# Loading the second layer's weight products two pieces at a time, into a ring of four pairs

## The diff under test

Two pieces that follow one another are kept side by side in DRAM, and one transfer of 512 KB brings both, with 4 KB in a row for each of the 128 partitions. The ring has four places of two pieces (eight pieces), where it had nine of one. A place is refilled once both of its pieces are done, and TensorE waits for the whole pair ahead of each of its two pieces.

```diff
-    NSLOT = 9
+    NSLOT = 4
...
-    w_products = nc.dram_tensor("w_products", (NWQ, P, 2 * KH * P), F32).ap()
+    w_products = nc.dram_tensor("w_products", (NWQ // 2, P, 2, 2 * KH * P), F32).ap()
...
-            w_ring = sb(ctx, "w_ring", [P, NSLOT, 2, KH, P], F32R)
+            w_ring = sb(ctx, "w_ring", [P, NSLOT, 2, 2, KH, P], F32R)
...
+        def pair_number(w):
+
+            return w // NM // 2 * NM + w % NM
...
-                    sp.dma_start(w_products[m], w_new[:, m % NNEW].rearrange("p a k f -> p (a k f)").bitcast(F32)
+                    sp.dma_start(w_products[pair_number(m), :, m // NM % 2], w_new[:, m % NNEW].rearrange("p a k f -> p (a k f)").bitcast(F32)
                                  ).then_inc(w_stored[m % NNEW], 16)
...
-            def load_w(m):
-
-                if m >= NSLOT:
-                    sp.wait_ge(m_done, m - NSLOT + 1)
-                elif (m + 1) * KH * P <= NR * S:
+            def load_w(t):
+
+                if t >= NSLOT:
+                    sp.wait_ge(m_done, 2 * (t - NSLOT + 1))
+                elif (t + 1) * 2 * KH * P <= NR * S:
                     sp.wait_ge(h_done, (NT1 - 2) * FC)
                 else:
                     sp.wait_ge(h_done, NT1 * FC)
-                wait_stored(sp, w_number(*pieces[m]))
-                sp.dma_start(w_ring[:, m % NSLOT].rearrange("p a k f -> p (a k f)").bitcast(F32),
-                             w_products[w_number(*pieces[m])]).then_inc(w_in[m % NSLOT], 16)
+                for a in range(2):
+                    wait_stored(sp, w_number(*pieces[2 * t + a]))
+                sp.dma_start(w_ring[:, t % NSLOT].rearrange("p b a k f -> p b (a k f)").bitcast(F32),
+                             w_products[pair_number(w_number(*pieces[2 * t]))]).then_inc(w_in[t % NSLOT], 16)
...
-            for m in range(NSLOT):
-                load_w(m)
-            for m in range(NSLOT, NW):
-                load_w(m)
-                u, product, part, a = pieces[m - NSLOT]
+            for t in range(NSLOT):
+                load_w(t)
+            for t in range(NSLOT, NW // 2):
+                load_w(t)
+                u, product, part, a = pieces[2 * (t - NSLOT)]
                 group = u // UG
-                if a == 0:
-                    continue
...
-                pe.wait_ge(w_in[m % NSLOT], 16 * (m // NSLOT + 1))
+                pe.wait_ge(w_in[m // 2 % NSLOT], 16 * (m // 2 // NSLOT + 1))
...
-                    w_hi, w_lo = w_ring[:, m % NSLOT, 0, kc, :], w_ring[:, m % NSLOT, 1, kc, :]
+                    w_hi, w_lo = (w_ring[:, m // 2 % NSLOT, a, part, kc, :] for part in range(2))
```

## The computation

```python
x = attention(q, k, v, p)            # (4608, 512): softmax attention onto 32 packed rows, then back
h = x @ moe_w_in                     # layer 1, (512, 2048)
g = h * tanh(softplus(h))
x = g @ moe_w_out                    # (2048, 512)
h = x @ moe2_w_in                    # layer 2
g = h - tanh(h)
y = g @ moe2_w_out                   # all float32
```

## The kernel as it stood

| | |
|---|---|
| time, median of 3 runs | 1413.24 us (1411.36 to 1413.53) |
| the profiled execution: time, span | 1410.57 us, 1408.6 us |
| TensorE busy with matmuls | 1390.1 us (99%) |
| VectorE, ScalarE busy | 783.4 us, 732.0 us |
| loads into `w_ring` | 560 of 256 KB, from 680.9 us to 1399.1 us |
| share of TensorE in the chain that ended last | 97% |

### Profiler output for the unedited kernel

The page is one execution under the profiler, slowest core; times in us unless marked ns, Lnnn a source line. Parts: engine busy times, 40 slices in busy tenths (PEclk is TensorE's granted clock), DMA queues, the critical chain, the costliest instruction groups (busy, mean ns, idle before and its releaser), DMA issues.

```text
span 1408.6 us, 25549 instructions
## 1 busy us (share of the span) xinstructions
PE 1390.1 (99%) x9668; PEld 1226.1 (87%) x9668; DVE 783.4 (56%) x1189; ACT 732.0 (52%) x1372; POOL 132.9 (9%) x182
## 2 busy tenths in 40 slices
PE   5999999999999999999999999999999999999999
PEld 3899989899898998999988888888888888888899
DVE  5643352543525335363436596668855795668566
ACT  4656465664656656564544445444545454444453
POOL 0001321212222222222000000000000000000000
PEclk9999999999999999999999999999999999999999
DMA  7844654666546565333156777767776877677899
GB/s 268 293 155 154 195 195 136 222 190 214 197 142 236 155 219 182 119 135 122 48 176 194 253 209 235 198 206 255 219 212 193 264 212 225 194 223 208 273 376 326
DMA packets 194233, 289.79 MB, mean 206 GB/s; under 512 B 43840, under 2 KB 71232, under 8 KB 194112
## 3 DMA queue, kind: packets, MB, share of 16 engines
q1 hardware_dynamic: 194112, 288.16, 64.5%
HBM read 236.32 MB, written 51.77 MB: 205 GB/s over the span
## 4 chain that ended last, share of the span: by engine, by line
PE 97%; DMA 1%; DVE 1%; ACT 1%; issue 0%; SPq 0%; ACTq 0%; DVEq 0%
PE y_ps L760 9%; PE y_ps L758 9%; PE y_ps L759 9%; PE y_ps L809 9%; PE y_ps L810 9%; PE y_ps L808 9%; PE h_ps L808 7%; PE h_ps L810 7%; PE h_ps L809 7%; PE h_ps L741 6%; PE h_ps L743 5%; PE h_ps L742 5%; PE at_ps L664 2%; PE at_ps L622 1%; PE at_ps L600 1%; PE at_ps L644 1%
## 5 line engine op out<-in xcount | busy, mean ns | idle before, releaser
L1211 DVE TENSOR_TENSOR g_lo<-g_all,g_hi 128x288 fp32r<-128x288 f32 x256 | 122.2, 477 | 342.5 <-ACT g_hi L924 341.2
L758 PE MATMUL y_ps<-g_hi,w_out_hi 128*128 128x288 f32 x1024 | 302.0, 295 | 0.0
L760 PE MATMUL y_ps<-g_hi,w_out_lo 128*128 128x288 f32 x1024 | 301.6, 294 | 0.0
L759 PE MATMUL y_ps<-g_lo,w_out_hi 128*128 128x288 f32 x1024 | 301.4, 294 | 0.0
L918 ACT ACTIVATE g_all<-h_ps 128x288 f32<-128x288 f32 x256 | 105.9, 414 | 242.5 <-PE h_ps L743 241.7
L759 PEld LDWEIGHTS y_ps<-g_lo,w_out_hi 128*128 128x128 f32 x1024 | 192.1, 188 | 0.0
L758 PEld LDWEIGHTS y_ps<-g_hi,w_out_hi 128*128 128x128 f32 x1024 | 192.1, 188 | 0.0
L760 PEld LDWEIGHTS y_ps<-g_hi,w_out_lo 128*128 128x128 f32 x1024 | 192.1, 188 | 0.0
L741 PE MATMUL h_ps<-a_hi,up_hi 128*128 128x288 f32 x512 | 158.5, 310 | 5.2 <-DVE a_lo L1173 5.2
L743 PE MATMUL h_ps<-a_hi,up_lo 128*128 128x288 f32 x512 | 151.4, 296 | 0.0
L742 PE MATMUL h_ps<-a_lo,up_hi 128*128 128x288 f32 x512 | 151.2, 295 | 0.0
(11 more groups left out here) (132 smaller groups left out, 2635.4 us busy)
## 6 DMA issues: line engine op xcount, KB each, us to landing
w_ring<-w_products SPq DMA_DIRECT2D x560, 256.0 KB, 3.0
w_in_raw<-in_moe_w_in SPq DMA_DIRECT2D x32, 1024.0 KB, 5.3
w_products<-w_new SPq DMA_DIRECT2D x112, 256.0 KB, 2.2
v_nat<-in_v SPq DMA_DIRECT2D x16, 640.0 KB, 5.7
kT<-in_k SPq DMA_DIRECT2D x16, 576.0 KB, 4.9
qT<-in_q SPq DMA_DIRECT2D x16, 576.0 KB, 5.7
x_layer<-y_sb SPq DMA_DIRECT2D x64, 144.0 KB, 3.4
w_raw<-in_moe_w_out SPq DMA_DIRECT2D x16, 512.0 KB, 4.1
```

The source lines that it names most:

```text
L758: nc.tensor.matmul(y_ps[j][:, 0:HT], w_out_hi[:, c, js], gh, start=c == 0, stop=False)
L759: nc.tensor.matmul(y_ps[j][:, 0:HT], w_out_hi[:, c, js], gl, start=False, stop=False)
L760: last = nc.tensor.matmul(y_ps[j][:, 0:HT], w_out_lo[:, c, js], gh, start=False, stop=c == FC - 1)
L1211: nc.vector.tensor_tensor(g_lo1[:, n % 4, :], g_all1[:, n % 2, :], g_hi1[:, n % 4, :].bitcast(F32), ALU.subtract).then_inc(g_lo_ready, 1)
```

## Timing with the edit

Run time went up by 1.3%.

| | before | after |
|---|---|---|
| time, median of 4 runs | 1413.31 us (1411.36 to 1413.53) | 1431.72 us (1430.58 to 1433.0) |
| ratio, 95% interval | | 1.0133 (1.012 to 1.0147) |
| the profiled execution: span | 1408.6 us | 1428.7 us |
| DMA packets, of them under 512 B | 194233, 43840 | 153909, 39360 |

The change makes the kernel 18.4 us slower. The work is the same: 9668 matmuls in both. The packets fell by 40324. Of these, 280 x 128 = 35840 come from 4 KB packets in place of pairs of 2 KB, and 4480 are small ones, 16 for each of the 280 transfers saved (the last 4 are in another queue). The fewer packets bought no time.

The account below looks back on a forecast made before the run. The prediction took TensorE to bound the kernel where the change acts, in layer 2. It summed 1413.2 + 1.3 = 1414.5 us, expecting 1 to 2 us more stall at the last group's start, with a range of 1411.3 to 1421 us.

Parts of the forecast that it names:

- That TensorE bounds layer 2 and that the change gives back under 1 us: Layer 2: matmuls follow one another without a gap, so the change can give back only about 0.8 us.
- the prediction's 0.8 us: From 1320 to 1400 us: TensorE's whole wait for a piece of w before the change.
- The leads: Layer 2: lead falls from eight pieces to six, 10.8 to 8.1 us with 512 columns, 5.7 to 4.2 us with 256.
- The landing of a pair in the last group: Last group: 512 KB should land in about 3.8 us on a quiet queue, just covered by the lead once backlog is gone.
- few stalls, because a stall also drains the queue: Last group, after its start: few further stalls expected once the backlog is gone.
- The stalls at the start of the last group: Start of the last group: the backlog stalls TensorE for 1 to 2 us more.
- the 1.3 us that the sum set for the whole loss: Whole kernel: 1.3 us added to 1413.2 us, giving 1414.5 us, no change beyond 0.2%.
- The way to the other side: Last group: pairs keep landing after about 5 us, 0.7 us lost in each of 14 rounds, about 10 us, ending at 1423 us.
- Slower by over 0.2%: Whole kernel: outcome slower by over 0.2%, chance 0.28, against 0.67 for within 0.2% and 0.05 for faster.

## Afterwards

### Why the prediction was wrong

**The cause.** The change cost 18.4 us (1431.72 against 1413.31 us) because loads of w are asked for six pieces ahead of their use and not eight, and come by twos, so that TensorE waits until both pieces have landed. In the last group of layer 2, where a piece is used up in 0.72 us, six pieces are 4.3 us, and a load of 512 KB landed after 5.0 us (median). TensorE's weight loads waited 19.3 us in all for w, 16.7 us of it in the last group. With a fifth pair in the ring, so that the lead is eight pieces again and all else as in the change, the kernel took 1415.97 us. With seven single pieces in the ring, a lead of six and nothing in pairs, it took 1424.71 us, which is 11.2 us lost by the lead alone. The other 7 us come with the pairs. They are not the size of the transfers: with four pairs and the old transfers of 256 KB the kernel took 1434.07 us.

**That TensorE bounds layer 2 and that the change gives back under 1 us: right.** Before, its matmuls followed each other at 0.118 to 0.226 us. It waited 0.5 us for w; the prediction's 0.8 us added 0.5 us of the weight loads and 0.3 us of the matmuls, which are one and the same stall, seen in two queues. Halving the transfers and saving 40324 packets brought nothing, as no engine on the chain waited for them.

**The leads: right.** The prediction said that they fall from 10.8 to 8.1 us with 512 columns, and from 5.7 to 4.2 us with 256. With 512 columns that was enough almost everywhere: three stalls of 2.6 us together, in a stretch in which the median landing took 3.8 us and the slowest 8.8 us.

**The landing of a pair in the last group: this step failed.** The prediction took 512 KB to land in 3.8 us on a quiet queue, worked out between loads of 256 KB and 1024 KB elsewhere, and held that the last group would become as quiet after the first stalls: "few stalls, because a stall also drains the queue". Before the last group a pair did land after 3.8 us (median, 680 to 1326 us). The stalls at the start of the last group came as said, too: 1.8 us in 3 stalls up to 1340 us. But the queue never became quiet. From 1340 to 1400 us a pair landed after 5.0 us, and the weight loads waited another 10.1 us in 14 stalls. Up to the end about three pairs were on their way at once, an estimate: 298 GB/s x 5.0 us is 1.5 MB, and three pairs are 1.57 MB. A stall of TensorE does not empty the queue, since every pair that TensorE finishes asks for the next one at once. Fewer pieces on their way helped little: with nine, eight and seven single pieces in the ring, one landed after 4.7, 4.8 and 4.3 us in this stretch. The trace of before had the number that should have been used, 4.7 us for half the bytes; that a pair would land sooner there than a single piece did had no measurement behind it. So the 1.3 us that the sum set for the whole loss measured 18.4 us.

**The way to the other side was the right one, and too small.** It said: if a pair lands after 5 us, a round of four pairs lasts 5.0 + 1.4 = 6.4 us in place of 5.7 us, 10 us in all, 1423 us. The median landing was 5.0 us as it said. The round came out at 8 x 6 x 60/408 = 7.06 us. Two things were missing: a pair after a stall takes 1.73 us, not 1.44 us (the first matmul holds the next up for 0.38 us in place of 0.12 us), which makes 6.7 us, and landings spread from 4.0 to 6.5 us. TensorE waits for the late ones, which no early one makes good; that they make up the remaining 0.3 us is argued and was not measured by itself. Fourteen rounds at 7.06 - 5.76 = 1.30 us are 18 us; at least 16.7 us were counted in the last group, and up to 3.4 us ahead of it.

**The chances.** Slower by over 0.2% had 0.28, and the range ended at 1421 us, short even of the 1423 us of its own slower case. The lead of 4.2 us stood under the measured landing of 4.7 us in the same paragraph. That comparison alone spoke for a stall in every round, and should have made it the likeliest case; there were 14 stalls in the 60 us, which are 8.5 rounds.

### What to carry to other kernels

In a ring, compare the lead (places less the one in use, times the use of one) with the landing in the busiest stretch, under its own traffic, and not with the landing of a quiet queue or the median of the span. If the lead is shorter, a round of the ring lasts at least about a landing plus the use of one place, and the loss comes back round after round. Grouping pieces takes away lead twice: a place comes free only when the whole group is done, and the first piece of a group can't start until the whole group has landed. Eight pieces in four pairs cost 15.5 us more than eight pieces one by one (1431.72 against 1416.19 us). Of this 8.5 us are what a seventh in place of an eighth single piece costs, that is one piece less of lead, and 7.0 us come with the pairs at the same lead.

### What the runs showed of the hardware

Loads landed later where the traffic was dense: 256 KB after 2.5 us at the least, after 2.9 us (median) from 900 to 1300 us, and after 4.7 us in the last group; 512 KB after 3.3 us at the least, 3.8 us (median) from 680 to 1326 us, and 5.0 us in the last group. For one transfer, the Trainium skill, in "DMA: Bandwidth & Descriptors", section "Anatomy of one DMA", gives about 2.0 us plus the bytes over 436 GB/s, measured with transfers issued by GpSimd; that is an estimate of 2.6 and 3.2 us here. The shortest landings of these traces, 2.5 and 3.3 us, agree. In the last group the measured landings decide, and they are about 2 us longer.

Larger transfers gave no more throughput by themselves. In the same 60 us, nine single pieces of 256 KB moved 375 GB/s, five pairs of 512 KB 343 GB/s, four pairs 298 GB/s, and four pairs brought by 256 KB transfers 308 GB/s. These figures follow the 497, 471, 408 and 408 matmuls that TensorE did in that time, since each piece is loaded for six of them, so they do not show the most that such transfers can move. The same page of the Trainium skill, in the section "Bandwidth", advises transfers of at least 1 MiB for 75% of the peak. In this kernel the step in that direction lost 18.4 us, because it took lead away, and 256 KB transfers with lead enough were the fastest of all six kernels.

A lower DMA share went with almost no waiting in one stretch and with much in another: from 680 to 1326 us it fell from 0.71 to 0.62 at the same GB/s (211 and 209), with three stalls, and in the last group from 1.03 to 0.89 with 25 idle times on w. The share alone says neither that the transfers are cheap nor that they are late. Nor did the larger packets bring it down: four pairs by transfers of 256 KB, with as many packets as before, had 0.62 as well from 680 to 1326 us, while seven single pieces had 0.71. It fell with the pairs, and why stays open.
